# Rows turned on VectorE instead of TensorE, weights split at a tile's front, attention's even sums in other banks

**Trace summary.** One profiled execution on the slowest core, in us unless ns is written; L12 is line 12 of the kernel. 1 busy time (PEld: TensorE's weight loads), 2 busy tenths in 40 slices (PEclk: granted clock), 3 DMA queues, 4 the chain that ended last, 5 costly groups with the idle time before them and its releaser, 6 DMA issues.

```text
span 1107.7 us, 24935 instructions
## 1 busy us (share of the span) xinstructions
PE 1039.0 (94%) x5786; PEld 892.1 (81%) x5787; DVE 608.4 (55%) x1721; ACT 425.7 (38%) x734; POOL 191.3 (17%) x292
## 2 busy tenths in 40 slices
PE   3779788998999999979999999999999999999997
PEld 3779788877888888868888877888888888888886
DVE  6797888674756658576666553622234223425422
ACT  1344354634435445355363324422233223333421
POOL 3232342530100101011101010110002100201111
PEclk9998989899999999989999999999999999999999
DMA  9787782642521613426434114742116211625440
GB/s 234 202 191 202 211 264 71 229 153 87 200 74 58 218 67 129 151 67 239 151 123 141 58 45 137 243 152 71 66 47 218 81 66 47 219 88 200 142 160 26
DMA packets 109941, 153.12 MB, mean 138 GB/s; under 512 B 53127, under 2 KB 69511, under 8 KB 109904
## 3 DMA queue, kind: packets, MB, share of 16 engines
q1 hardware_dynamic: 86304, 72.01, 22.7%
q0 software_dynamic: 22384, 80.62, 20.9%
q10 hardware_dynamic: 1216, 0.04, 0.1%
HBM read 122.59 MB, written 31.10 MB: 139 GB/s over the span
## 4 chain that ended last, share of the span: by engine, by line
PE 81%; DVE 10%; issue 5%; DMA 2%; ACT 1%; SPq 1%; DVEq 0%; POOL 0%; ACTq 0%; POOLq 0%
PE ps L1334 32%; PE ps L1354 31%; PE ps L1366 5%; PE ps L550 3%; PE ps L1327 2%; PE ps L582 2%; PE ps L1383 2%; PE ps L605 1%; PE ps L1375 1%; DVE xb L776 1%; PE ps L564 1%; DVE t L713 1%; DVE ek L737 1%; DMA kb<-in_k 1%; PE ps L592 1%
## 5 line engine op out<-in xcount | busy, mean ns | idle before, releaser
L1354 PE MATMUL ps<-wts,hs 128*128 (+1 forms) x1608 | 403.7, 400 | 3.2 <-DVE x L1499 1.7
L1334 PE MATMUL ps<-wts,xs 128*128 (+1 forms) x1608 | 379.6, 392 | 9.7 <-DVE wts L1476 7.1
L1334 PEld LDWEIGHTS ps<-wts,xs 128*128 128x128 f32 x1608 | 303.6, 189 | 74.3 <-issue 10.9
L1354 PEld LDWEIGHTS ps<-wts,hs 128*128 128x128 f32 x1608 | 293.1, 189 | 62.7 <-issue 4.0
L1282 ACT ACTIVATE hr<-ps 128x512 f32<-128x512 f32 x134 | 79.9, 597 | 233.3 <-PE ps L1334 230.0
L1481 DVE TENSOR_TENSOR xs<-ps,xs 128x512 fp32r<-128x512 f32 x68 | 47.0, 692 | 213.3 <-ACT xs L1239 213.3
L1246 ACT CAST hs<-ps 128x512 fp32r<-128x512 f32 x134 | 78.3, 586 | 206.5 <-PE ps L1354 137.8
L1487 DVE TENSOR_TENSOR hs<-ps,hs 128x512 fp32r<-128x512 f32 x134 | 92.0, 687 | 102.4 <-ACT hs L1246 96.6
L1476 DVE TENSOR_TENSOR wts<-stage,wts 128x2048 f32 x48 | 107.6, 2285 | 0.0
L291 POOL DMA_DIRECT2D stage<-in_w x52 | 39.3, 756 | 384.6 <-DVE wts L1476 363.5
L1232 ACT CAST wts<-stage 128x2048 f32 x48 | 89.1, 1909 | 0.3
(11 more groups left out here) (221 smaller groups left out, 1007.1 us busy)
## 6 DMA issues: line engine op xcount, KB each, us to landing
stage<-in_w POOLq DMA_DIRECT2D x52, 1024.0 KB, 7.3
xa<-rows SPq DMA_DIRECT2D x68, 256.0 KB, 2.8
xring<-rows SPq DMA_DIRECT2D x67, 258.0 KB, 2.9
vaug<-in_v SPq DMA_DIRECT2D x72, 128.0 KB
kb<-in_k SPq DMA_DIRECT2D x8, 1024.0 KB, 6.4
qb<-in_q SPq DMA_DIRECT2D x8, 1024.0 KB, 8.4
stage<-in_w SPq DMA_DIRECT2D x4, 1024.0 KB, 12.1
rows<-padrow SPq DMA_DIRECT2D x15, 258.0 KB, 2.8
```

Source lines behind the costliest of these rows:

```text
L1334: i = nc.tensor.matmul(ps[:, 1 + half, :], xs[:, a, c, :], wts[:, bass.ds(x & 1, 1), w, c * F + half * 512:c * F + half * 512 + 512].rearr ...
L1354: i = nc.tensor.matmul(ps[:, bank, :], hs[:, a, c, :], wts[:, bass.ds(x & 1, 1), w, KC * F + c * D:KC * F + (c + 1) * D].rearrange("p o n ...
```

**Timings so far.**

| | before |
|---|---|
| median of 3 runs | 1113.98 us (1109.69 to 1115.52) |
| profiled execution, its own time | 1109.46 us |
| its span in the profile | 1107.7 us |
| TensorE matmul busy | 1039.0 us (94%) |
| VectorE / ScalarE / GpSimd busy | 608.4 (55%) / 425.7 (38%) / 191.3 us (17%) |
| granted TensorE clock, mean | 0.981 |
| loads `xa<-rows` | 68, 256 KB each, 2.8 us to landing |
| chain that ended last | PE 81%, DVE 10%, issue 5%, DMA 2% |

**Task.**

```python
k_s = softmax(k, axis=2); q_s = softmax(q, axis=-1)
x = rows(q_s @ (k_s^T @ v))                        # (4608, 512)
# first mixture: only rows with x @ w_skip > 0, expert by argmax(x @ w_gate)
x[mask] += gate[mask, None] * (relu(x[mask] @ w1[e]) @ w2[e])
# second mixture: expert by argmax(normalised x @ normalised emb / tau)
xn = x / (norm(x) + 1e-06)
out[mask] = gate[mask, None] * (relu(x[mask] @ w1[e]) @ w2[e])
```

**Change tried.** Row loads come as four pieces, each a quarter of the columns on 32 partitions. One VectorE transpose of 32x32 blocks replaces TensorE's four transposes and their PSUM bank; the rows of `w1` are reordered on the host to match. The weights' high and low parts are made at the front of a tile rather than after its relu and hidden layer, and ScalarE's routing steps are shifted by a tile. In attention the sums of even batches go to banks 0 to 3 in turn; the even `kv` is issued in the last step of a round, ahead of that step's row transposes; the norms move behind the next round's first output, and `choose_lead` and `k_subtract` move back. The padding is copied from memory to memory.

```diff
+def newton_sqrt_twice(dve, st, y, s, t, twice_s):
+
+    st.did(dve.tensor_scalar(twice_s, s, 2.0, None, ALU.mult))
+    st.then(dve.tensor_scalar(t.bitcast(U32), s.bitcast(U32), 1, None, ALU.logical_shift_right))
+    st.then(dve.tensor_scalar(y.bitcast(U32), t.bitcast(U32), SQRT_SEED + TWICE, None, ALU.add))
+    for _ in range(3):
+        st.then(dve.reciprocal(t, y))
+        st.then(dve.tensor_tensor(t, t, twice_s, ALU.mult))
+        st.then(dve.scalar_tensor_tensor(y, y, 0.5, t, ALU.mult, ALU.add))
 
...
+        xq = sb("xq", [P, KC, P])
...
+        def rows_load(sp, src, landed):
+
+
+            for q in range(4):
+                sp.dma_start(xa[32 * q:32 * q + 32, :, :], src[:, q * P:(q + 1) * P].rearrange("(r p) n -> p r n", p=32)
+                             ).then_inc(landed, 16)
...
+        def kv_ps(b):
+            first = 6 if b % 2 else 2 * (b // 2 % 2)
+            return ps[:, first:first + 2, :].rearrange("p a n -> p (a n)")[:, 0:PAIRS * KV_STEP].rearrange(
+                "p (r n) -> p r n", n=KV_STEP)
...
-                    pe.wait_ge(s["ksub"], 1 if b == 0 else b + 2 - b % 2)
                     pe.wait_ge(s["ek"], b + 1)
+                    if b % 2 == 0 and b > 0:
+                        pe.wait_ge(s["xev"], G * (b // 2) - 1)
...
                     if j == 1 and not first:
                         kv(2 * n + 1, (0, 1, 2))
+                    if j == 2 and not first:
                         kv(2 * n + 1, (3,))
+                    if j == G - 1 and not last:
+                        kv(nxt, (0, 1, 2, 3))
...
-                if not last:
                     x_T(n, G - 1)
                     logits(n, G - 2)
                     logits(n, G - 1)
-                    kv(nxt, (3,))
 
             def last_rows():
...
-                newton_sqrt(dve, st, nrm[:, :], ssq[:, n % 2, :], nt[:, :], half[:, 0, :], half[:, 1, :])
-                st.then(dve.tensor_scalar(nrm[:, :], nrm[:, :], EPS_NORM, None, ALU.add))
+                newton_sqrt_twice(dve, st, nrm[:, :], ssq[:, n % 2, :], nt[:, :], twice[:, :])
+                st.then(dve.tensor_scalar(nrm[:, :], nrm[:, :], 0.5, EPS_NORM, ALU.mult, ALU.add))
...
-            norms(0)
...
                 x_out(n, 0)
+                norms(n - 1)
                 choose(n - 1)
...
-                if n == 2:
-                    choose_lead(dve, st, 0)
...
                 x_out(n, 6)
+                if n == 2:
+                    choose_lead(dve, st, 0)
+                x_out(n, 7)
                 if not last:
                     k_subtract(nxt + 1)
                 else:
                     first_low(1)
-                x_out(n, 7)
                 x_out(n, 8)
                 if not last:
                     q_max(n + 1, 1)
-                    norms(n)
                 if n < SUP - 2:
                     k_fold(nxt + 2)
 
...
-                    sp.dma_start(rows[bass.ds(at, P), :], padrow[:, :]).then_inc(z["fill"], 16)
+                    sp.dma_start(rows[bass.ds(at, P), :], rows[PAD_ROWS:PAD_ROWS + P, :]).then_inc(z["fill"], 16)
...
-                    sp.dma_start(xa[:, :], rows[bass.ds(at, P), 0:D]).then_inc(z["xa"], 16)
+                    rows_load(sp, rows[bass.ds(at, P), :], z["xa"])
...
-                at_tile, after = spread(act, [(0, 0, high_part), (0, 1, high_part), (1, 2, high_part), (1, 3, high_part)])
+                _, after = spread(act, [(0, 0, high_part), (0, 1, high_part), (1, 2, high_part), (1, 3, high_part)])
+                ahead, _ = spread(act, [(0, 0, high_part), (1, 2, high_part)])
...
                     act.wait_ge(z["x_T"], t + 1)
-                    nc.scalar.copy(xs[:, 0, :, :], ps[:, 0, :].rearrange("p (c t) -> p c t", t=P)
-                                   ).then_inc(z["xs_hi"], 1)
+                    act.wait_ge(z["mm1"], 2 * t)
+                    nc.scalar.copy(xs[:, 0, :, :], xq[:, :, :]).then_inc(z["xs_hi"], 1)
...
-                lag1, lag2, lag2b = (lagging(act, n) for n in (1, 2, 2))
+                lag2, lag2b, lag3 = (lagging(act, n) for n in (2, 2, 3))
 
                 def routing(g):
-                    return ((lambda: lag2(g, x2_T)), (lambda: lag2b(g, lexp)), (lambda: lag1(g, squares))) if route else [None] * 3
+                    return ((lambda: lag2(g, x2_T)), (lambda: lag3(g, lexp)), (lambda: lag2b(g, squares))) if route else [None] * 3
 
                 def tile(x, t, g, x1, plan, routes=None, within=None, late_rows=False):
 
-                    after_rows, between, at_end = routes or routing(g)
+                    first_step, second_step, third_step = routes or routing(g)
                     for half in range(2):
+                        if plan:
+                            (amid if half else ahead)(x, t)
                         act.wait_ge(z["mm1"], 2 * g + half + 1)
                         act.wait_ge(z["h_T"], 2 * g)
                         nc.scalar.activation(hr[:, half * 512:(half + 1) * 512], ps[:, 1 + half, :], ACT.Relu
...
                         within()
                     if not late_rows:
                         xs_high(g + 1)
-                    if after_rows:
-                        after_rows()
-                    if plan:
-                        at_tile(x, t)
+                    if first_step:
+                        first_step()
+                    if second_step:
+                        second_step()
+                    if third_step:
+                        third_step()
                     h_high(g, 0)
-                    if between:
-                        between()
                     h_high(g, 1)
                     if late_rows:
                         xs_high(g + 1)
-                    if at_end:
-                        at_end()
 
                 def last_routing(e):
 
...
-                def x_T(t):
-
-                    pe.wait_ge(z["xa"], 16 * (t + 1))
-                    pe.wait_ge(z["xs_lo"], t)
-                    for c in range(KC):
-                        i = nc.tensor.transpose(ps[:, 0, c * P:(c + 1) * P], xa[:, c * P:(c + 1) * P],
-                                                ident[:, :])
-                    i.then_inc(z["x_T"], 1)
...
-                    if not late_rows:
-                        x_T(g + 1)
...
+                def x_T(t):
+                    dve.wait_ge(z["xa"], XA * (t + 1))
+                    dve.wait_ge(z["xs_lo"], t)
+                    dve.transpose(xq[:, :, :].rearrange("p c (r t) -> p c r t", t=32),
+                                  xa[:, :, :].rearrange("p r (c i) -> p c r i", i=32)).then_inc(z["x_T"], 1)
+
                 def xs_low(t):
                     dve.wait_ge(z["xs_hi"], t + 1)
-                    dve.tensor_tensor(xs[:, 1, :, :], ps[:, 0, :].rearrange("p (c t) -> p c t", t=P),
+                    dve.tensor_tensor(xs[:, 1, :, :], xq[:, :, :],
                                       xs[:, 0, :, :].bitcast(F32), ALU.subtract).then_inc(z["xs_lo"], 1)
 
...
 
                     first_step, second_step, between = routes or routing(g)
                     if not late_rows:
+                        x_T(g + 1)
+                    if plan:
+                        at_tile(x, t)
+                    if not late_rows:
                         xs_low(g + 1)
                     if first_step:
                         first_step()
...
                         between()
                     output()
                     h_low(g, 1)
-                    if plan:
-                        at_tile(x, t)
                     if late_rows:
+                        x_T(g + 1)
                         xs_low(g + 1)
                     if at_end:
                         at_end()
...
 
                 if route:
                     choose_last, place_last, make_table = tail
...
+    w1 = _np.concatenate([inputs["moe_w1"], inputs["moe2_w1"]])
+    host["w1"] = _np.ascontiguousarray(w1.reshape(2 * E, 4, KC, 32, F).swapaxes(1, 2).reshape(w1.shape))
```

More of the change, by code:

```diff
@@ L49 @@
 SQRT_SEED = 532487669
+TWICE = 1 << 23
 class Steps:
@@ L75, in newton_sqrt @@
         st.then(dve.tensor_scalar(half_y, y, 0.5, None, ALU.mult))
[L76 to L80, removed]
+        st.then(dve.scalar_tensor_tensor(y, t, half_s, half_y, ALU.mult, ALU.add))
+def newton_sqrt_twice(dve, st, y, s, t, twice_s):
[6 more added lines that the diff above has]
+        st.then(dve.scalar_tensor_tensor(y, y, 0.5, t, ALU.mult, ALU.add))
 def program(nc, q, k, v, w_skip, w_gate, emb, tau, w1, w2, out):
@@ L124, in program @@
         seqi = sb("seqi", [1, LOOK], I32)
-        padrow = sb("padrow", [P, ROW])
         stage = sb("stage", [P, WE])
@@ L226, in program @@
         nt = sb("nt", [P, G], F32, tmp)
-        half = sb("half", [P, 2, G], F32, tmp)
+        twice = sb("twice", [P, G], F32, tmp)
         lg = sb("lg", [P, G, 2, E], F32, tmp)
@@ L242, in program @@
         spare = xb[0:E, 1, 0:2, 0:D]
+        padrow = xb[:, 1, G - 1, :]
         embn, embq = spare[:, 0, :], spare[:, 1, :]
```

(45 more changed lines are left out.)

**Estimate beforehand.** The prediction took TensorE to bound the kernel from about 300 us on, with VectorE on the chain in attention. Its terms were 1114 - 38 (row transposes) - 4 (attention) + 3 (taken back) = 1075 us, range 1062 to 1092.

**After the run.** Change in run time: -1.7%.

| | before | after |
|---|---|---|
| median of 4 runs | 1111.96 us (1109.69 to 1115.52) | 1092.06 us (1089.97 to 1094.02) |
| ratio to before, 95% interval | | 0.9825 [0.9802, 0.9848] |
| profiled execution, its own time / span | 1109.46 / 1107.7 us | 1094.02 / 1092.4 us |
| TensorE matmul busy | 1039.0 us, 5786 instructions | 1024.0 us, 5514 instructions |
| VectorE busy | 608.4 us | 647.0 us |

The kernel is 20 us (1.75%) faster, half of the 39 us forecast.

What follows compares the result with a forecast made beforehand.

Steps and rivals of the forecast that it cites:

- The failed step: Expert tiles: four row transposes taken off TensorE save 0.56 us in each of 68 tiles, 38 us, all on the path.
- this wait: First expert stage: without row transposes, the hidden layer's transposes may wait a little for the second Relu; within the 3 us.
- busy through the whole stretch: From about 300 us on: TensorE is always busy and bounds the kernel, so only work taken off it counts.
- I take back about 3 us: Expert stages: about 3 us lost to later loads and padding at stage starts and a wait for the second Relu.
- The later loads and the padding: Start of each stage: loads in 512-byte pieces landing after 2.74 us and padding read from memory are exposed; within the 3 us.
- The VectorE transpose: Each tile: one 128x512 transpose on VectorE, estimated at 0.7 to 1.5 us; even 2 us would fit its idle time.
- The strongest way to a slower kernel: All 68 tiles: slow transpose and early weights' split delay products by 1 us or more, near 1145 us; slower given 0.04.
- Attention, 4 us forecast: Attention: moved, shortened norms and even sums' banks freed earlier give TensorE back 4 us of the 18.

**Why the time fell by half of what was predicted.**

**The cause of the 20 us.** TensorE no longer transposes the tiles' rows. With the rows transposed on TensorE again and all else kept, the kernel took 1107.8 us instead of 1092.1: 15.7 us. In the traces the two kernels differ by 18.8 us from the first expert product to the end, and 15.6 us of this stand in the second expert stage, whose 32 tiles take 377.8 us without the transposes and 393.4 us with them. Attention's part alone, on the kernel before, gave 6.3 us (1104.6 against 1110.9). Reordering the weights' split and the routing steps, with the padding copied from memory, made no gain by itself: the kernel that had it beside attention's part, but not the VectorE transposes, took 1107.8, and the one with attention's part alone 1104.6. This difference of 3 us is inside the spread of the runs.

**The failed step: 0.56 us in each of 68 tiles, "all of it on the path".** The prediction took the interval from the transposes' first weight load to the next product's as the gain in every tile, 38 us. Mechanism and sign were right, the term mis-sized: it measured 15.7 us. In the second stage a tile shrank from 12.29 to 11.81 us, 0.49 us on average: the first half of the second layer, which now follows the first layer directly, holds the weight loads 2.72 us instead of 2.65. In the first stage a plain tile (no new expert's weights) shrank by 0.22 us only (13.71 to 13.49). There small steps follow the first layer, and the trace shows the weight loads idle 0.26 us before them and 0.17 us before the second layer, with no releaser, where before there was no gap. That these gaps are TensorE's own issuing, formerly hidden behind the transposes, is argued from the profile and was not tried. In an expert's first tile nothing was gained: 14.1 us with the rows on either engine, 13.7 before the change, because ScalarE's second piece of the weights' split now stands ahead of the second Relu, which starts 6.53 instead of 5.86 us into the tile, and TensorE waits for it. The prediction named this wait, but laid it to the missing row transposes; with them back on TensorE it was 0.19 us instead of 0.62, and the tile still took 14.1. Nor was TensorE "busy through the whole stretch": before the change it was busy 29.5 of 36.5 us around an expert with a single tile, and 37.8 of 41.2 us where the stages meet.

**"I take back about 3 us", for the stages' starts above all.** This term was too small. The switch, the three tiles where the first expert stage gives way to the second, took 52.3 instead of 41.2 us. The later loads and the padding, on which the prediction put it, were a small part: from the last operation on the second stage's tile list to the first product of the rows it names, 13.5 us passed instead of 12.2 in a kernel where that list was on time again. With whole-row loads and the rows back on TensorE the switch still took 52.7 us. The main part is a step that the prediction did not price: the exponential of the router's logits now lags three tiles, so the last one runs in the third tile of the second stage, behind both Relus, 7.4 us later against that tile's start. The second mixture's tile list, built on VectorE, was finished 5.8 us later, and TensorE ran dry. With that one exponential moved to where it had been, the switch took 46.2 us and the kernel 1087.0 us. The gap has a second price: after it the granted clock was 0.75 to 0.86 instead of 1.00, and another kernel with the same code there, but a clock of 1.00 at the end, was 3.2 us quicker over the same stretch.

**The VectorE transpose** was estimated at 0.7 to 1.5 us and took 0.70, wholly hidden in the second stage, as foretold. The strongest way to a slower kernel, VectorE holding up each product, did not come about. Without the split in front a part of it would have: with the split in its old places on both engines the kernel took 1101.1 us, 9 us more, and in its trace the transpose queues behind 4.5 us of splitting.

**Attention, 4 us forecast.** Alone it gave 6.3 us. The change's own profile showed 2.2 us, but there the stretch varies: in six kernels with the same attention it took 203 to 213 us. The two largest values (211.2 and 212.9) go with a clock of 0.86 between 150 and 200 us, against 0.93 to 0.97 in the other four. In both a VectorE operation is held for 4.4 us; but so it is in one with 205.2 us. Putting the step with that operation back alone gave 1090.3 against 1092.1 us, inside the spread, so its worth stays open.

**The sum.** 38 + 4 - 3 = 39 us were forecast. By runs it is 15.7 for the transposes, 6.3 for attention and 3 lost, 19 us, beside 19.9 measured. These three are the steps between neighbours in one chain of kernels, so they must add up to the whole; that they do is no proof. That the 3 us lost equal the 3 us forecast is luck: between the last two kernels named under the cause, with and without the reordering, the switch of the stages lost 11.3 us and the pair around the single tile gained 7.3, and the prediction had neither. The miss of about 20 us is the transposes' term, 22 us too large, with attention 2 us better than forecast. The time lies just outside the range, which ended at 1092.

**What to carry to other kernels.**

An operation taken off the busiest engine is worth what the period of the tile shrinks by, not its own duration: look at what follows it, for issue time and for waits on the engine before, that it was hiding. When a step is given a longer lag, follow its last instance: here the lag helped in the steady state, and at the end of the stage it lies on the chain of whatever is built from the last tile. Where an engine takes on a new early step, the long work queued ahead of it must move as well.

**What the runs showed of the hardware that was not expected.**

- A VectorE operation on 1x8 elements took 4.40 us (151.54 to 155.94) while GpSimd subtracted tensors from 150.80 to 155.92; the same operation took 0.15 us before the change. The Trainium skill, "SBUF — State Buffer", section "SBUF: two separate sides", says that a VectorE operation with two inputs in that memory and a GpSimd operation that reads it exclude each other: whichever starts first has the shared port for the whole instruction. By that rule it waits for the GpSimd instruction that came first, and the trace agrees in that it ended 0.02 us after GpSimd did. But GpSimd ran five instructions of about 1.02 us there, and a wait for one of them would have been over far sooner; why it lasted through all of them stays open. In two other kernels the same operation, at the same place, took 4.42 us, in three others 0.62 or 0.63.
- Transposes of 128x128 `f32` hold TensorE's weight loads 0.14 us each (0.56 us for four), while VectorE turns 128x512 elements in blocks of 32x32 in 0.70 us, at the price of loads in four pieces and of reordered weights. 68 loads became 272. Each piece lands in 2.0 us instead of 2.8, but the issue of four takes 1.84 us (at 660.52) where one took 0.35, so that rows issued at 660.52 were waited for until 664.88, 4.4 us, against 2.8 us before (663.59 to 666.37).
- In the switch of the stages the granted clock went from 1.00 to a mean of 0.75 (of 1.00 and the lower level, 0.50) after a stretch in which TensorE was busy 1.41 of 6 us, and stood at 0.86 over the following 24 us. In another run almost the same gap (2.31 of 7 us busy) was followed by 0.74 over 10.5 us and then by 1.00 over 21 us. The two runs do not show what made the difference.
